# Other key chunks for the down-sampled attention, and three sums moved from VectorE to GpSimd

## What was changed

The 144 down-sampled keys are split into chunks of 128 and 16. `v_four` and `v_down` get 128 partitions; the first chunk of v is loaded by ScalarE's queue as before, the 16 groups of the second by a transfer of their own on SyncE's queue (`load_v_few`), to partitions 64 to 79. The partitions of the second chunk's slots that are not loaded are cleared once. The transposes of the second chunk take 80 keys (64 to 143), of which the product uses 16 rows. The warm-up matmuls write other banks too. The first load of raw weights is issued one unit later. The three sums of the first tokens go from VectorE (`first_x_sum`) to GpSimd (`x_sums`) in the same periods ten to twelve; the weight sums and splits around them move by a period or are doubled up, `local_sum` comes ahead of `x_low`, GpSimd does `plain_low(0)` ahead of `weight_sums(2)`, and ScalarE's `weight_high(2)` moves from before the first tanh to behind `copy_c(1, C21)`.

```diff
--- before.py
+++ after.py
@@ -67,6 +67,10 @@
     THIRD = SD // 3
     DROWS = D + THIRD
 
+    FEW = SD - P
+    KEYS = (slice(0, P), slice(SD - FEW - D, SD))
+    ROWS = (slice(0, P), slice(D, D + FEW))
+
     T = 384
     SUPER = 2 * T
     NS = TOK // SUPER
@@ -185,13 +189,13 @@
         v_win = [low.tile(f"v_win{i}", [KW, NW, P]) for i in range(2)]
 
         early = Room(RING + 2 * WIN_BYTES, RING + 2 * WIN_BYTES + 4 * WS)
-        v_four = [room.tile(f"v_four{i}", [HALF, 2, FACTOR, P]) for i, room in enumerate((low, early))]
-        v_down = [low.tile(f"v_down{i}", [HALF, 2, P]) for i in range(2)]
+        v_four = [room.tile(f"v_four{i}", [P, 2, FACTOR, P]) for i, room in enumerate((low, early))]
+        v_down = [low.tile(f"v_down{i}", [P, 2, P]) for i in range(2)]
         prob_d = [room.tile(f"prob_d{i}", [DROWS, 3, SD]) for i, room in enumerate((low, low, early))]
 
         prob_tl = [low.tile(f"prob_tl{i}", [KW, 2, TURNED * P]) for i in range(2)]
         REST = HALF + 3 * DROWS
-        prob_tr = [room.tile(f"prob_tr{i}", [HALF, 2, REST]) for i, room in enumerate((sums, low))]
+        prob_tr = [room.tile(f"prob_tr{i}", [P, 2, REST]) for i, room in enumerate((sums, low))]
         ident = low.tile("ident", [P, P])
         row_max = low.tile("row_max", [P, COLS])
         neg_max = low.tile("neg_max", [P, 3])
@@ -217,6 +221,7 @@
         s_const = sem("consts_ready")
         s_cols = sem("row_columns_ready")
         s_zeros = sem("zeros_ready")
+        s_four = sem("v_four_cleared")
         s_band = sem("band_ready")
         s_mask = sem("mask_ready")
         s_sl = sem("local_scores_done")
@@ -393,6 +398,13 @@
                 wait(sp, s_val, u - 1)
                 sp.dma_start(v_win[u % 2][:, :, :], v_windows[u // PAIRS, u % PAIRS]).then_inc(s_v[u % 2], 16)
 
+            def load_v_few(u):
+
+
+                wait(sp, s_vd, u - 1)
+                sp.dma_start(v_four[u % 2][ROWS[1], 1, :, :].rearrange("p f n -> p (f n)"),
+                             v_flat[u * P * S + P * FACTOR * P:(u + 1) * P * S].rearrange("(p x) -> p x", p=FEW)).then_inc(s_v4[u % 2], 16)
+
             def two_chunks(src, first, step):
 
                 return bass.AP(src.tensor, src[first].offset, [[SLOT, P], [step * P * SLOT, 2], [1, SLOT]])
@@ -494,11 +506,16 @@
             load_qk(0)
             load_qk(1)
             load_qk(2)
+
+            sp.wait_ge(s_four, 2)
+            load_v_few(0)
             for u in range(UNITS):
+                if u + 1 < UNITS:
+                    load_v_few(u + 1)
                 if u + 3 < UNITS:
                     load_qk(u + 3)
                 load_v(u)
-                if u == 1:
+                if u == 2:
                     load_raw(0)
                 if u == 8:
                     load_raw(1)
@@ -555,7 +572,7 @@
                                    pattern=[[-1, P]], channel_multiplier=1).then_inc(s_const, 1)
 
             def value_sums(u):
-                pool.wait_ge(s_v4[u % 2], 16 * (u // 2 + 1))
+                pool.wait_ge(s_v4[u % 2], 32 * (u // 2 + 1))
                 four = v_four[u % 2]
                 pool.tensor_tensor(four[:, :, 0:2, :], four[:, :, 0:2, :], four[:, :, 2:4, :], ALU.add).then_inc(s_vd_step, 1)
 
@@ -661,21 +678,27 @@
                 normalise(t - 1)
                 if t < UNITS:
                     value_sums(t)
-                if t == 4:
+                if t == 5:
                     weight_sums(0, (0, 1))
-                if t == 5:
+                if t == 6:
                     weight_sums(0, (2, 3))
-                if 8 <= t < 12:
-                    first_weight_low(t - 8)
-                if t == 12:
+                if t == 8:
+                    first_weight_low(0)
+                    first_weight_low(1)
+                if t == 9:
+                    first_weight_low(2)
+                    first_weight_low(3)
+                if 10 <= t < 13:
+                    x_sums(0, (t - 10,))
+                if t == 13:
                     weight_sums(1, (0, 1))
-                if t == 13:
+                if t == 14:
                     weight_sums(1, (2, 3))
             x_last_sum(0)
-            weight_sums(2)
 
             pool.wait_ge(s_xlo, splits(0, 4))
             plain_low(0)
+            weight_sums(2)
 
             pool.wait_ge(s_glo, 2)
             weight_low(2)
@@ -719,8 +742,9 @@
         def _(pe):
             pe.wait_ge(s_zeros, 1)
 
-            for _ in range(8):
-                pe.matmul(down[:, :], zeros_b[:, 0:P], zeros_b[:, :], start=True, stop=True)
+
+            for b in (2, *B_R, 2, *B_R, 2, 2):
+                pe.matmul(bank[b][:, :], zeros_b[:, 0:P], zeros_b[:, :], start=True, stop=True)
             pe.wait_ge(s_const, 2)
             pe.wait_ge(s_mask, 4)
 
@@ -779,7 +803,7 @@
 
                 for c in range(3):
                     spot = HALF + c * DROWS
-                    mm = pe.transpose(bk[0:HALF, spot:spot + DROWS], prob_d[u % 3][:, c, hh * HALF:(hh + 1) * HALF],
+                    mm = pe.transpose(bk[0:ROWS[hh].stop, spot:spot + DROWS], prob_d[u % 3][:, c, KEYS[hh]],
                                       ident[0:DROWS, 0:DROWS])
                 mm.then_inc(s_tr, 1)
 
@@ -801,13 +825,13 @@
 
             def turned_down(u, c, hh):
 
-                return prob_tr[u % 2][:, c, HALF:REST].rearrange("p (n q) -> p n q", n=3)[:, :, hh * D:hh * D + THIRD]
+                return prob_tr[u % 2][ROWS[c], c, HALF:REST].rearrange("p (n q) -> p n q", n=3)[:, :, hh * D:hh * D + THIRD]
 
             def down_values(u):
                 pe.wait_ge(s_vd, u + 1)
                 for c in range(2):
                     for hh in range(2):
-                        mm = pe.matmul(values_out[hh * D:(hh + 1) * D, S:S + SD], v_down[u % 2][:, c, hh * D:(hh + 1) * D],
+                        mm = pe.matmul(values_out[hh * D:(hh + 1) * D, S:S + SD], v_down[u % 2][ROWS[c], c, hh * D:(hh + 1) * D],
                                        turned_down(u, c, hh), start=(c == 0), stop=(c == 1),
                                        skip_group_check=True)
                 mm.then_inc(s_vald, 1)
@@ -1029,9 +1053,10 @@
         def _(act):
             def load_v_four(u):
 
+
                 wait(act, s_vd, u - 1)
-                act.dma_start(v_four[u % 2][:, :, :, :].rearrange("p c f n -> p c (f n)"),
-                             v_flat[u * P * S:(u + 1) * P * S].rearrange("(c p x) -> p c x", c=2, p=HALF)).then_inc(s_v4[u % 2], 16)
+                act.dma_start(v_four[u % 2][:, 0, :, :].rearrange("p f n -> p (f n)"),
+                             v_flat[u * P * S:u * P * S + P * FACTOR * P].rearrange("(p x) -> p x", p=P)).then_inc(s_v4[u % 2], 16)
 
             def exp_local(u):
                 act.wait_ge(s_sub, u + 1)
@@ -1064,7 +1089,8 @@
             def copy_rest(u, hh):
                 act.wait_ge(s_tr, 2 * u + hh + 1)
                 wait(act, s_vald, u - 1)
-                act.activation(prob_tr[u % 2][:, hh, :], bank[B_R[hh]][0:HALF, 0:REST], ACT.Copy).then_inc(s_cr, 1)
+                rows = slice(0, ROWS[hh].stop)
+                act.activation(prob_tr[u % 2][rows, hh, :], bank[B_R[hh]][rows, 0:REST], ACT.Copy).then_inc(s_cr, 1)
 
             def copy_down(u):
                 act.wait_ge(s_vald, u + 1)
@@ -1201,9 +1227,6 @@
                 if t == UNITS + 1:
                     x_high(0, 4)
                     plain_high(0)
-
-                    act.wait_ge(s_vd, UNITS)
-                    weight_high(2)
                     tanh(0, C11)
                 if t < UNITS:
                     exp_local(t)
@@ -1212,11 +1235,11 @@
                 if t < UNITS:
                     down_bias(t)
                     exp_down(t)
-                if 6 <= t < 8:
-                    half_weight_high(0, t - 6)
+                if 7 <= t < 9:
+                    half_weight_high(0, t - 7)
                 if 12 <= t < 14:
                     x_high(0, (1, 7)[t - 12])
-                if t == 14:
+                if t == 15:
                     half_weight_high(1, 0)
                 if t == UNITS:
                     x_high(0, 3)
@@ -1236,6 +1259,9 @@
             copy_c(1, C22)
             g_high(0, 1)
             copy_c(1, C21)
+
+            act.wait_ge(s_vd, UNITS)
+            weight_high(2)
             plain_high(1)
             for n in range(1, N1):
                 first_quad(n)
@@ -1374,16 +1400,10 @@
                 dve.tensor_tensor(x_op[:, p - 1, 1, :, :], x_source(s % NS, p), x_op[:, p - 1, 0, :, :].bitcast(F32),
                                   ALU.subtract).then_inc(s_xlo, 1)
 
-            def first_x_sum(step):
-
-                b11, b12, b22 = (x_block(0, *i) for i in ((0, 0), (0, 1), (1, 1)))
-
-                dve.wait_ge(s_x, PAIRS * -(-SUPER // S))
-                wait(dve, s_t, step)
-                dst, one, other = ((tmp[:, 0, :, :], b22, b12), (b12, b12, b11), (tmp[:, 1, :, :], b22, b12))[step]
```

(11 more changed lines are left out.)

## The program it belongs to

```python
# attention: batch 4, 8 heads, 576 tokens, head size 64
q_d, k_d, v_d = (means of 4 neighbouring tokens of q, k, v)      # 144 tokens
out_d = softmax(scale * q_d @ k_d.T) @ v_d
out_up = repeat(out_d, 4)                                        # back to 576
out_local = softmax(where(|i - j| < 4, scale * q @ k.T, -1e9)) @ v
x = (out_up + out_local) as 2304 tokens x 512
# first MLP: w_in 512x2048, w_out 2048x512
h = x @ w_in;  x = (h - tanh(h)) @ w_out
# second MLP: w_gate and w_val 512x1536, w_out 1536x512
out = (sigmoid(x @ w_gate) * (x @ w_val)) @ w_out
```

## The kernel as it stood

| | |
|---|---|
| median of 3 runs | 920.0 us |
| profiled execution | 921.94 us, span 920.1 us |
| PE busy | 887.6 us, 96% |
| DVE busy | 584.3 us, 63% |
| ACT busy | 381.2 us, 41% |
| POOL busy | 286.9 us, 31% |
| issue on the chain that ended last, 0 to 125 us | 13.7% |
| start of a period's first transpose on that chain | 44.93, 50.25, 55.59 us: 5.3 us a period |
| start of DVE's local_max on that chain | 81.78, 87.96, 94.17 us: 6.2 us a period |

### Its profile

How to read it: one execution, slowest core, us unless ns; L and a number is a source line. 1 busy time by engine, 2 the same in 40 slices (tenths; PEclk the granted TensorE clock), 3 DMA queues, 4 the chain that set the end, 5 groups by cost and what they waited for, 6 DMA issues and landing times.

```text
span 920.1 us, 15648 instructions
## 1 busy us (share of the span) xinstructions
PE 887.6 (96%) x6088; PEld 836.1 (91%) x6088; DVE 584.3 (63%) x922; ACT 381.2 (41%) x720; POOL 286.9 (31%) x234
## 2 busy tenths in 40 slices
PE   6989989998999999999998999999999999999997
PEld 4877789998999999999997899999999999999996
DVE  7898865657866568656587556566544456544445
ACT  4676854544423234323253643544222243222221
POOL 4878865773111001030017756712200001000000
PEclk9999999999999999999999999999999999999999
DMA  8896576659645354545232877679665555665511
GB/s 242 223 219 169 192 274 236 258 192 379 250 151 223 144 220 148 213 163 205 93 109 89 341 287 279 271 267 381 265 251 206 206 206 206 237 244 206 206 47 68
DMA packets 35817, 197.01 MB, mean 214 GB/s; under 512 B 3392, under 2 KB 4928, under 8 KB 22688
## 3 DMA queue, kind: packets, MB, share of 16 engines
q1 hardware_dynamic: 29072, 161.64, 48.1%
q0 software_dynamic: 4032, 29.36, 8.3%
q10 hardware_dynamic: 2640, 5.01, 2.1%
HBM read 139.90 MB, written 56.10 MB: 213 GB/s over the span
## 4 chain that ended last, share of the span: by engine, by line
PE 83%; POOL 4%; issue 4%; DVE 4%; DMA 2%; ACT 2%; SPq 0%; ACTq 0%; DVEq 0%; POOLq 0%
PE banks L819 43%; PE banks L891 18%; PE banks L1007 16%; PE banks L765 1%; DMA mid_raw<-in_moe_w_out_dram 1%; PE banks L793 1%; POOL win L599 1%; PE banks L739 1%; PE banks L750 1%; DVE x_op L1374 1%; PE banks L782 1%; DMA v_four<-in_v_dram 1%; POOL mid L613 1%; POOL win_raw L587 0%; PE banks L810 0%
## 5 line engine op out<-in xcount | busy, mean ns | idle before, releaser
L819 PE MATMUL banks<-x_op,pair 128*128 128x384 f32 x1512 | 276.9, 335 | 1.7 <-DVE cg_sum L1561 1.7
L819 PEld LDWEIGHTS banks<-x_op,pair 128*128 128x128 f32 x1512 | 265.1, 188 | 9.7 <-DVE cg_sum L1561 2.1
L891 PE MATMUL banks<-g_parts,mid 128*128 128x384 f32 x1152 | 227.3, 336 | 4.3 <-DVE x_all L1466 4.1
L819 PE MATMUL banks<-x_op,win 128*128 128x384 f32 x1008 | 204.0, 338 | 6.2 <-ACT c_sum L1121 5.1
L891 PEld LDWEIGHTS banks<-g_parts,mid 128*128 128x128 f32 x1152 | 203.0, 189 | 5.9 <-DVE x_all L1466 5.9
L819 PEld LDWEIGHTS banks<-x_op,win 128*128 128x128 f32 x1008 | 178.7, 190 | 7.6 <-ACT c_sum L1121 5.7
L1007 PE MATMUL banks<-wout,p_parts 128*128 128x512 f32 x648 | 163.5, 393 | 1.7 <-issue 1.7
L1466 DVE TENSOR_TENSOR x_all<-banks,x_all 128x384 f32<-128x384 f32 x168 | 92.7, 556 | 83.0 <-PE banks L891 82.6
L1007 PEld LDWEIGHTS banks<-wout,p_parts 128*128 128x128 f32 x648 | 120.3, 188 | 22.6 <-issue 2.1
L1586 DVE TENSOR_TENSOR x_all<-banks,x_all 128x512 f32<-128x512 f32 x90 | 62.2, 691 | 113.6 <-PE banks L1007 113.6
L626 POOL DMA_DIRECT2D wout<-kept_out x12 | 6.5, 540 | 211.4 <-PE banks L1007 211.4
(11 more groups left out here) (99 smaller groups left out, 993.3 us busy)
## 6 DMA issues: line engine op xcount, KB each, us to landing
pair<-kept_pair SPq DMA_DIRECT2D x24, 1792.0 KB, 10.8
win<-kept_in SPq DMA_DIRECT2D x16, 1792.0 KB, 7.3
kept_pair<-pair SPq DMA_DIRECT2D x12, 1792.0 KB, 11.6
mid<-kept_mid POOLq DMA_DIRECT2D x16, 1024.0 KB, 5.1
kept_in<-win SPq DMA_DIRECT2D x8, 1792.0 KB, 6.1
wout<-kept_out POOLq DMA_DIRECT2D x12, 1024.0 KB, 11.8
kept_mid<-mid SPq DMA_DIRECT2D x8, 1024.0 KB, 5.0
kept_out<-wout SPq DMA_DIRECT2D x6, 1024.0 KB, 14.2
```

The source lines that it names most:

```text
L819: mm = pe.matmul(bk[:, 0:T], weights[:, w, p - 1, kk, :], x_op[:, p - 1, x, kk, :], start=(first and kk == 0 and a == 0), stop=(last and k ...
L891: mm = pe.matmul(bk[:, 0:T], w[:, wp, f, m * P:(m + 1) * P], g[:, gp, 2 * f + t, :], start=(f == 0 and a == 0), stop=(f == 1 and a == 2))
```

## Forecast, written ahead of the run

The prediction took VectorE, busy 9.86 of 10 us, to pace the first 105 us, with GpSimd pacing the changed periods. It summed 920.0 - 2.5 - 0.5 + 0.5 = 917.5 us, range 913.5 to 922.0.

## Measured

The kernel now needs 1.0% less time.

| kernel | median of its runs | lowest to highest |
|---|---|---|
| before | 919.72 us (4) | 917.88 to 920.88 |
| changed | 910.54 us (4) | 907.75 to 911.70 |

The ratio of the changed kernel to the one before is 0.9899, with a 95% interval of 0.9873 to 0.9925: 9.2 us faster, where 2.5 us were forecast. The profiled executions are 921.94 us (span 920.1) before and 911.66 us (span 909.9) after. In larger sets of runs further down the kernel before ranges from 913 to 925 us around a median of 919 to 921 us; why it scatters so is part of the finding.

A forecast was written before the change was run, and what follows sets the result against it.

The forecast's parts named there:

- The v load: Load of v_four, spread over more partitions but as two transfers: TensorE's issue gaps may move or shrink, 0 to 3 us.
- The order behind the attention: Behind the attention: weight_high(2) moved behind the first tanhs frees TensorE of most of 1.1 + 2.5 us idle, about 2.5 us.
- The sums moved to GpSimd: Three sums leave VectorE, about 6 us, and cost GpSimd 6 to 7.5 us: 0 to 1 us won in the loop.
- GpSimd becomes what paces them: Periods eight to twelve: GpSimd's work rises to 6.5 to 6.9 us, with perhaps 1.5 us of lead to spend.
- about 45 us on either engine: Work summed over periods eight to fourteen, the same on VectorE or GpSimd, hence 0 to 1 us won in the loop.
- The term at nothing: Keys as 128 and 16 leave row lengths of transposes, copies and value sums alone, so their times stay.
- The stated way to be slower: Five GpSimd-paced periods lengthen by 1 us each and v's second transfer arrives late: 922.5 us; slower given 0.20.

## Afterwards

### Why the prediction was too small

The direction was right and the time was not: 917.5 us with a range down to 913.5, against 910.54 measured, so 2.5 us of gain forecast and 9.2 us found. The main cause of the gain is the new load of v: alone with its products it brought 5.9 us. The step that failed is the term of this load, which the sum put at next to nothing.

**The v load (forecast 0 to 3 us and next to nothing in the sum; measured about 6).** The prediction saw the 3.38 us gap of TensorE under nearly full DMA queues and said that it "may move or shrink". Its sum then took 2.5 us off for the order behind the attention, 0.5 off and 0.5 on, without naming the last two, though both its other ranges, 0 to 1 us for the sums and 0 to 3 us for the load, held gains only; their middles would have given 915.5 us. With the new key chunks and their load alone the kernel took 913.31 us against 919.23, ratio 0.9939 (0.9914 to 0.9964), and the gaps were gone. Three things were missing:
- It took VectorE for what paces the first 105 us. In the kernel before the chain that ended last runs through TensorE alone from 13.7 to 74 us, so there a gap of TensorE costs its whole length.
- It counted one gap and not its sequel. Before, TensorE stood idle 2.9 us at 19 us and 3.4 us at 66 us, and after each ran 3.4 us at a granted clock of about half, which costs 1.7 us more. By the start of VectorE's maxima unit 3 gained 4.3 us and unit 11 another 4.1 us at just these places.
- It gave the form of the transfer no price. With the new loads and the old products of 72 and 72 keys (which multiply the wrong rows of v) the kernel took 908.89 us; with the new products and the old load 915.05 us. So it is the load, not the products.

The form that did best is one transfer over all 128 partitions. With it the DMA engines moved 298 to 307 GB/s while they were busy from 12 to 60 us (six traces); with every other form 219 to 286 (fourteen traces). With transfers of 72 and 72 partitions the kernel took 915.28 us, with 80 and 64 on opposite halves 910.43, with 128 and 16 it took 907.14. The Trainium skill, "SBUF — State Buffer", section "Can I just issue two DMAs to hit both halves?", states: "The only way to hit all 16 ports is one transfer spanning all 128 partitions." The trace agrees in direction, by those rates; the ports themselves stand in no trace here.

The gaps end with instruction fetch. The queue listed as "instruction" moves 48 packets of 16 KB in the whole run, one for about 254 of TensorE's 12,176 instructions. In the kernel before, by the DMA view of 19.3 to 22.2 us (packets, MB, share of 16 engines):

```profile
q1 hardware_dynamic: 222, 0.46, 63.1%
q10 hardware_dynamic: 96, 0.17, 23.3%
q8 instruction: 1, 0.02, 2.7%
```

That is 1.25 us of one engine (0.027 x 16 x 2.9) for a 16 KB packet, inside a gap of 2.9 us. Short windows of this view show when each packet starts. Six of the gaps (us):

| kernel | packet starts | TensorE stops | TensorE resumes | from packet to resuming |
|---|---|---|---|---|
| before | 19.3 | 19.34 | 22.19 | 2.9 |
| before | 66.7 | 66.25 | 69.64 | 2.9 |
| raw weights later | 44.4 | 46.60 | 47.44 | 3.0 |
| raw weights later | 59.2 | 60.78 | 62.42 | 3.2 |
| SyncE held back | 18.1 | 18.86 | 20.89 | 2.8 |
| transfers of 72 and 72 | 31.6 | 33.30 | 34.68 | 3.1 |

The twenty traces have 19 gaps of over 0.3 us in the attention that name no releaser, and in all 19 TensorE resumes 2.6 to 3.2 us after the start of such a packet, whether it had stopped 0.5 us ahead of that start or 2.8 us behind it. Most packets pass without a gap: in the kernel before 11 of the 14 between 12 and 112 us. So the gaps read as waits for a packet that came late for TensorE. Why it comes late under the old load is argued only: no run moves the fetch alone, and no trace shows when a packet is asked for.

Four other explanations were tried and fell. Holding SyncE back with the same wait: 920.80 us. A fuller spread of the 72 partitions over DMA engines, as transfers of 64 and 8: 920.56 us. The second queue: 912.90 us with both transfers on one. The raw weights loaded a unit later: 921.28 us alone, and 909.59 us with the load put back early in the changed kernel. What stays open is how much the full 128 partitions are worth: 80 and 64 keys, whichever half the second went to (911.21 and 910.43 us), and 128 partitions in pieces of 72 and 56 (908.93 us) keep a good part of the gain, though a short gap is back in each trace, and the last is not clearly apart from the 907.14 and 908.89 us of the full transfer, which were measured on other chips.

**The order behind the attention (forecast 2.5 us, measured 3 to 4.5).** Right in mechanism, small in size. ScalarE did hold the first tanh back behind `weight_high(2)`, which waited for GpSimd. With this part alone the kernel took 914.71 us against 919.23 (ratio 0.9968). TensorE was idle 3.5 us between 115 and 124 us, and then had a clock of 0.61 for 4 us, another 3.1 us at half speed, worth 1.6. The prediction added the idle and left out the clock.

**The sums moved to GpSimd (forecast 0 to 1 us won, measured nothing by itself and about 2.4 us lost in the end).** "GpSimd becomes what paces them" was right: in the changed kernel the chain runs through GpSimd alone from 54.2 to 88.7 us, and GpSimd is busy 34.16 of 35 us. The balance was not: "about 45 us on either engine" took VectorE's sums at "1.80 us twice and 2.43 us once". The 1.80 us is a mean of two unlike ones, 2.60 and 1.01 us. In the kernel with the new load and order but the sums left on VectorE the three took 0.96, 1.00 and 1.01 us, 3.0 us in all instead of 6.0; GpSimd takes 1.82 us for each. That kernel ran in 907.14 us, against 909.59 with the sums on GpSimd. On the kernel before the same move measured a ratio of 1.0003. The shorter sums do not come with the new load: in the traces with only the raw weights later, and with only the order behind the attention changed, all three took 0.95 to 1.00 us as well. What the long ones share is a GpSimd instruction beside them: the sum of 2.60 us lay over a scaling of 0.91 us and the end of one of 1.36 us. In the 907.14 us kernel it is GpSimd that gave way: its 0.73 us `v_down` sum took 1.26 us in just the five periods in which VectorE had an x sum or x_low. The Trainium skill, "SBUF — State Buffer", section "Who interferes with whom", says that a VectorE instruction with two inputs in SBUF and a GpSimd one that reads it contend. The traces are in keeping with that, and no run here put one of the sums beside an idle GpSimd.

**The term at nothing ("their times stay").** For transposes, copies and value sums this held; TensorE's products with v were not in the list, and they lengthened by 0.15 us a unit, 0.64 us instead of 0.49, so that the plain period took 5.45 us instead of 5.30. Between units 3 and 10 the changed kernel lost 0.8 us of its lead in this way.

**The stated way to be slower (five lengthened periods and a late second transfer, 922.5 us).** The periods did lengthen: from the maxima of unit 9 to those of unit 15 the changed kernel took 38.8 us, the kernel with the same load and the sums on VectorE 36.5, so 2.3 us in all and not 5. GpSimd's wait for v fell from 17.3 us in eight waits to 8.5 us in two, 6.8 us ahead of its first sum and 1.7 us up to 30.6 us, and TensorE shows no wait that comes of the second.

**The sum by the runs.** The new keys and load 5.9 us, the order behind the attention 4.5 us, the sums 0 to -2.4 us: 8.0 to 10.4 us by medians, against 9.2 measured. The close fit is in part luck, for the parts do not simply add: the first two together gained 13.9 us on their chip (907.14 against 921.06), 3.5 us more than each alone. Why is not shown. The best combination leaves the sums where they were: 907.14 us, ratio 0.9855 (0.9823 to 0.9886) to the kernel before.

### What to carry to other kernels

Where loads keep the DMA engines near nine tenths busy, look for transfers over 72 or 80 partitions and try them as one over 128, even at the price of an uneven split of the work: here the new load was worth about 6 of 920 us, without a byte less. An idle gap of TensorE that names no releaser is not noise; look for an instruction packet that started shortly before TensorE resumed, and price the gap with the half-clock stretch behind it. Whether a gap costs its length depends on the engine that the chain runs through there, and two engines busy 10.00 and 9.86 of 10 us are not told apart by their shares. The mean duration of a group can hide unlike instructions: before work is moved to the other engine, read each one, and what its neighbour did at that time. Test each part of a composite change by itself and without the others, for the fastest kernel here is the change without one of its parts.

### What the runs showed of the hardware

- The number of very short packets rose from 3392 to 3712, by 320. That is 16 x 4 + 16 x 16, as if a v load of 72 partitions ended with 12 of them and one of 128 or 16 partitions with 16; with v in transfers of 64 and 8 partitions it was 3584, which is 16 and 8. The Trainium skill, "DMA: Bandwidth & Descriptors", section "Why a DMA increments its semaphore by 16 and not by 1", has the number of engines as the largest up to 16 that divides the slowest dimension of both sides, which gives 12 for 72. The trace agrees with the count. Going from 12 to 16 and 8 by itself (64 and 8 partitions) brought nothing, 920.56 us.
- Three gaps of TensorE in the kernel before, of 2.9, 3.4 and 2.5 us, were followed by 3.4, 3.4 and 3.1 us at half the clock, at 22 to 26, 70 to 74 and 125 to 128 us.
- TensorE resumed 2.6 to 3.2 us after the start of a 16 KB instruction packet in all 19 gaps of over 0.3 us in the attention.
- The same fp32 subtraction of 128x768 elements took 0.94 to 2.86 us on VectorE, over twelve traces, and 1.82 us on GpSimd.
- A kernel's run-to-run scatter went with the gaps: eight kernels with v in 72 partitions ran over 7 to 12 us (12 to 35 runs each), six with the transfer over 128 partitions over 2 to 6 us (4 to 12 runs each).
